# Second mixture of experts: the first layer's products in Strassen's scheme, by half layers

### What does this kernel compute?

```
# attention: q, k, v (2, 8, 1152, 64), queries pooled in pairs -> x (1152, 512)
# first mixture: each row goes to one of 8 experts, 288 slots per expert
# second mixture: N, D, E, F = 1152, 512, 8, 1024
logits = x @ w_gate
P = np.exp(logits - logits.max())
for _ in range(8):
    P /= P.sum(1, keepdims=True) + 1e-09
    P /= P.sum(0, keepdims=True) + 1e-09
    P *= N / E
out = np.zeros((N, D), dtype=np.float32)
for e in range(E):
    h = np.maximum(x @ w1[e], 0.0)     # 1152x512 by 512x1024
    ye = h @ w2[e]                     # 1152x1024 by 1024x512
    out += P[:, e:e + 1] * ye
```

### What was edited?

The experts of the second mixture are worked in units of half the hidden width (512), sixteen units in all. The first unit is plain: the same matmuls of 384 columns as before. In the other fifteen the first layer is done in Strassen's scheme (Winograd's form): x is a 2 x 2 grid of blocks (half of D, half of the tokens), and so is the half layer's weight, and seven block products, of sums of blocks, stand for eight. One `quad` makes the seven products for 128 rows of each half of the weight block and 288 tokens of each half: 7 x 2 x 3 matmuls of 288 columns; a unit has four quads. The sums over tokens (T1 to T4) are made once on VectorE and kept split. The sums of weight blocks (S1 to S4) are made per unit on GpSimd, and seven factors in place of four blocks are split by ScalarE and GpSimd. Some products add up in PSUM; the rest is added by VectorE, partly from PSUM to PSUM, ahead of the ReLU. Each unit then runs the second layer for all 9 tiles of tokens with 12 matmuls of 512 columns each, so that VectorE adds twice as often to the accumulator. To make room, in attention the raw keys have one buffer in place of two, and queries, output rows and small tables are moved or share memory.

```diff
-        kraw = [rawf[:, u * S:(u + 1) * S] for u in (0, 1)]
+        kraw = rawf[:, 0:S]
+        qraw = rawf[:, S:S + 2 * Q].rearrange("p (two r) -> p two r", two=2)
+        assert Q * 2 == S
...
-        hs = [acts[:, HB + i * FC * TG:HB + (i + 1) * FC * TG].rearrange("p (f n) -> p f n", f=FC) for i in (0, 1)]
+        hs = [acts[:, HB + i * LF * N:HB + (i + 1) * LF * N].rearrange("p (l n) -> p l n", l=LF) for i in (0, 1)]
...
+        HN, QN, UF = N // 2, N // 4, FF // 4
+        NF, FW = 7, 2 * UF
+        A11, S2, S3, S1, A12, A22, S4 = range(NF)
+        PLAIN = {(0, 0): A11, (0, 1): A12, (1, 0): S1, (1, 1): A22}
...
+        PC11, PU2, PU3, PC22, PC21, PC12 = 0, 1, 2, 5, 6, 7
+        PB0 = (5, 6, 7, 1, 0, 2, 3, 5, 6)
+        PB = (1, 0, 2, 3, 5, 6, 7, 5, 6)
+        TILES0 = tuple(range(NT))
+        TILES = (0, 1, 5, 2, 3, 4, 6, 7, 8)
+        QUADS = ((0, 0), (1, 0), (0, 1), (1, 1))
...
                 if g >= 2:
-                    sp.wait_ge(ks_done if g > 2 else k0_done, 2 * (g - 2) if g > 2 else NC)
-                sp.dma_start(kraw[u], kg[g]).then_inc(k_loaded[u], 16)
+                    sp.wait_ge(ks_done, 2 * (g - 1))
...
+            def load_unit(e, u, U):
+                if not isinstance(U, int):
+                    sp.wait_ge(s_done, 4 * U - 4)
+                sp.wait_ge(w1_lo, pieces(U))
+                load_rw1(e, u)
+                sp.wait_ge(w2_lo, LF * U)
+                load_rw2(e, u)
...
+            def factor_lo(done, x, src):
+                pool.wait_ge(w1_hi, done)
+                pool.tensor_tensor(w1f[1][:, x, :, :], src, w1f[0][:, x, :, :].bitcast(F32),
+                                   ALU.subtract).then_inc(w1_lo, 1)
+
+            def factors_lo(U):
+                for x in range(NF):
+                    factor_lo(pieces(U) + x + 1, x, factor(x))
+            def second_lo(U):
+                for l in range(LF):
+                    pool.wait_ge(w2_hi, LF * U + l + 1)
+                    pool.tensor_tensor(w2f[1][:, l, :], rw2[:, l, :], w2f[0][:, l, :].bitcast(F32),
+                                       ALU.subtract).then_inc(w2_lo, 1)
+
+            def factor_sums(U):
+                b11, b12, b21, b22 = [rw1[:, k, 2 * j:2 * j + 2, :] for k in (0, 1) for j in (0, 1)]
+                pool.wait_ge(rw1_loaded, 32 * U + 32)
+                pool.tensor_tensor(factor(S1), b21, b22, ALU.add).then_inc(s_done, 1)
+                pool.tensor_tensor(factor(S3), b11, b21, ALU.subtract).then_inc(s_done, 1)
+                pool.wait_ge(s_done, 4 * U - 3)
+                pool.tensor_tensor(factor(S2), factor(S1), b11, ALU.subtract).then_inc(s_done, 1)
+                pool.wait_ge(s_done, 4 * U - 1)
+                pool.tensor_tensor(factor(S4), b12, factor(S2), ALU.subtract).then_inc(s_done, 1)
+
+            def plain_lo():
...
+            with pool.Fori(1, E) as e:
+                second_lo(2 * e - 1)
+                factor_sums(2 * e)
+                factors_lo(2 * e)
+                second_lo(2 * e)
+                factor_sums(2 * e + 1)
+                factors_lo(2 * e + 1)
...
+            def second_hi(U, ls):
+                for l in ls:
+                    if l == 0:
+                        act.wait_ge(rw2_loaded, 32 * U + 32)
+                        if isinstance(U, int) and U == 0:
+                            act.wait_ge(y_ready, DC * E)
+                        else:
+                            act.wait_ge(y2_ready, NT * U)
+                    split_hi(w2f[0][:, l, :], rw2[:, l, :], w2_hi)
+
+            def factors_hi(U):
+                s0 = 4 * U - 4
+                act.wait_ge(rw1_loaded, 32 * U + 32)
+                split_hi(w1f[0][:, A11, :, :], rw1[:, 0, 0:2, :], w1_hi)
+                act.wait_ge(s_done, s0 + 3)
+                split_hi(w1f[0][:, S2, :, :], rsum[:, 2, :, :], w1_hi)
+                split_hi(w1f[0][:, S3, :, :], rsum[:, 1, :, :], w1_hi)
+                split_hi(w1f[0][:, S1, :, :], rsum[:, 0, :, :], w1_hi)
+                split_hi(w1f[0][:, A12, :, :], rw1[:, 0, 2:4, :], w1_hi)
+                split_hi(w1f[0][:, A22, :, :], rw1[:, 1, 2:4, :], w1_hi)
+                act.wait_ge(s_done, s0 + 4)
+                split_hi(w1f[0][:, S4, :, :], rsum[:, 3, :, :], w1_hi)
+
...
+            def relu_hi(to, bank):
+                nc.scalar.activation(to, psum[:, bank, 0:QN], ACT.Relu).then_inc(h2_hi, 1)
+
+            def quad(U, q):
+                i, h = QUADS[q]
+                n = quads(U) + q
+                c1, c2 = slice(h * QN, (h + 1) * QN), slice(HN + h * QN, HN + (h + 1) * QN)
+                act.wait_ge(p_done, 7 * n + 1)
+                nc.scalar.activation(p1, psum[:, PC11, 0:QN], ACT.Copy).then_inc(p1_copied, 1)
+                if q < 2:
+                    second_hi(U, (2 * q, 2 * q + 1))
+                act.wait_ge(c_added, 3 * n + 1)
+                relu_hi(hs[0][:, 2 + i, c2], PC22)
+                act.wait_ge(p_done, 7 * n + 5)
+                relu_hi(hs[0][:, i, c1], PC11)
+                act.wait_ge(c_added, 3 * n + 2)
+                relu_hi(hs[0][:, 2 + i, c1], PC21)
+                act.wait_ge(c_added, 3 * n + 3)
+                relu_hi(hs[0][:, i, c2], PC12)
+
+            def unit(U, last=False):
+                for q in range(4):
+                    quad(U, q)
                 if not last:
-                    for f in range(FC):
-                        hi_w2(E + e + 1, f, DC * E + NT * (e + 1))
-
-            expert2(0, False, True)
+                    factors_hi(U + 1)
+
...
+            def relu_lo(n, k, l, cols, bank):
+                dve.wait_ge(h2_hi, 4 * n + k)
+                nc.vector.scalar_tensor_tensor(hs[1][:, l, cols], psum[:, bank, 0:QN], 0.0,
+                                               hs[0][:, l, cols].bitcast(F32), ALU.max,
+                                               ALU.subtract).then_inc(h2_done, 1)
+
+            def quad(U, q):
+                i, h = QUADS[q]
+                n = quads(U) + q
+                c1, c2 = slice(h * QN, (h + 1) * QN), slice(HN + h * QN, HN + (h + 1) * QN)
+                dve.wait_ge(p1_copied, n + 1)
+                dve.wait_ge(p_done, 7 * n + 2)
+                nc.vector.tensor_tensor(u2, psum[:, PU2, 0:QN], p1, ALU.add).then_inc(u_done, 1)
+                dve.wait_ge(u_done, 2 * n + 1)
+                dve.wait_ge(p_done, 7 * n + 3)
+                nc.vector.tensor_tensor(u3, psum[:, PU3, 0:QN], u2, ALU.add).then_inc(u_done, 1)
+                dve.wait_ge(u_done, 2 * n + 2)
+                dve.wait_ge(p_done, 7 * n + 4)
+                nc.vector.tensor_tensor(psum[:, PC22, 0:QN], psum[:, 3, 0:QN], u3, ALU.add).then_inc(c_added, 1)
+                relu_lo(n, 1, 2 + i, c2, PC22)
+                relu_lo(n, 2, i, c1, PC11)
+                dve.wait_ge(p_done, 7 * n + 6)
+                nc.vector.tensor_tensor(psum[:, PC21, 0:QN], psum[:, PU3, 0:QN], u2, ALU.add).then_inc(c_added, 1)
+                dve.wait_ge(p_done, 7 * n + 7)
+                nc.vector.tensor_tensor(psum[:, PC12, 0:QN], psum[:, 3, 0:QN], u2, ALU.add).then_inc(c_added, 1)
+                relu_lo(n, 3, 2 + i, c1, PC21)
+                relu_lo(n, 4, i, c2, PC12)
+
...
+            TERMS = ((0, 0), (0, 1), (1, 0))
+
...
+            def project(U, i, tile, bank):
+                for l in range(LF):
+                    if i == 0:
+                        pe.wait_ge(w2_lo, LF * U + l + 1)
+                    for a, z in TERMS:
+                        last = mm(psum[:, bank, :], hs[a][:, l, tile * P:(tile + 1) * P], w2f[z][:, l, :],
+                                  start=(l == 0 and (a, z) == (0, 0)), stop=(l == LF - 1 and (a, z) == (1, 0)))
+                last.then_inc(y2_ready, 1)
+
...
+            def from_tokens(j, h, half):
+                at = h * HN + half * QN
+                return lambda z, cc: xts[z][:, 2 * j + cc, at:at + QN]
+
+            def from_t1(half):
+                return lambda z, cc: t1s[z][:, 2 * cc + half, :]
+
+            def from_sums(ts, half):
+                return lambda z, cc: ts[z][:, cc, half * QN:(half + 1) * QN]
+
+            def product(bank, x, i, src, adds=False):
+
+                for cc in (0, 1):
+                    for a, z in TERMS:
+                        last = mm(psum[:, bank, 0:QN], w1f[a][:, x, cc, i * P:(i + 1) * P], src(z, cc),
+                                  start=(not adds and cc == 0 and (a, z) == (0, 0)),
+                                  stop=(cc == 1 and (a, z) == (1, 0)), skip_group_check=adds)
+                last.then_inc(p_done, 1)
+
+            def quad(U, q):
+                i, h = QUADS[q]
+                n = quads(U) + q
+                opening = isinstance(U, int) and U == 1 and q == 0
+
+                def factor_ready(x):
+                    if q == 0:
+                        pe.wait_ge(w1_lo, pieces(U) + x + 1)
+
+                factor_ready(A11)
+                if not opening:
+                    pe.wait_ge(h2_done, 4 * n - 2)
```

(189 more changed lines are left out.)

289 lines of the change are left out of this document (166 added, 123 removed).

### Where does the old version spend its time?

One profiled execution on the slowest core, in us unless ns is written; L12 is line 12 of the kernel. 1 busy time (PEld: TensorE's weight loads), 2 busy tenths in 40 slices (PEclk: granted clock), 3 DMA queues, 4 the chain that ended last, 5 costly groups with the idle time before them and its releaser, 6 DMA issues.

```text
span 1324.8 us, 20935 instructions
## 1 busy us (share of the span) xinstructions
PE 1291.6 (97%) x7696; PEld 1211.0 (91%) x7696; DVE 503.8 (38%) x1311; ACT 505.8 (38%) x1051; POOL 502.4 (38%) x424
## 2 busy tenths in 40 slices
PE   7999999959999999999999999999999999999998
PEld 6999999959999999888999999999999999999997
DVE  8999999942222222155222222222222222222221
ACT  6877777756654653113113113113113113113110
POOL 6555567349886775015005005005005005005000
PEclk9999999979999999999999999999999999999999
DMA  4364423146775554002002002002002002100000
GB/s 137 108 191 142 147 93 131 41 162 201 214 181 178 164 163 155 1 1 96 32 1 95 32 0 95 32 0 95 32 0 95 32 0 95 32 0 0 24 24 18
DMA packets 63745, 107.23 MB, mean 81 GB/s; under 512 B 6694, under 2 KB 21862, under 8 KB 63680
## 3 DMA queue, kind: packets, MB, share of 16 engines
q1 hardware_dynamic: 59088, 97.29, 22.2%
q10 hardware_dynamic: 2816, 4.72, 2.1%
q0 software_dynamic: 1776, 4.37, 0.9%
HBM read 94.92 MB, written 11.81 MB: 81 GB/s over the span
## 4 chain that ended last, share of the span: by engine, by line
PE 93%; DVE 3%; ACT 1%; DMA 1%; issue 1%; POOL 1%; POOLq 0%; DVEq 0%; ACTq 0%
PE psum L1289 37%; PE psum L1302 30%; PE psum L1321 8%; PE psum L1141 6%; PE psum L1151 6%; PE psum L1166 5%; PE psum L1184 1%; DMA raw<-in_moe_w_dram 1%; DVE raw L791 1%; PE psum L1278 1%; DVE acts L800 0%; POOL wsplit L492 0%; DMA raw<-in_k_dram 0%; PE psum L1251 0%; ACT wsplit L575 0%
## 5 line engine op out<-in xcount | busy, mean ns | idle before, releaser
L1289 PE MATMUL psum<-acts,wsplit 128*128 128x384 f32 (+1 forms) x3072 | 516.3, 328 | 0.8 <-DVE acts L993 0.6
L1289 PEld LDWEIGHTS psum<-acts,wsplit 128*128 128x128 f32 x3072 | 509.5, 189 | 3.1 <-POOL wsplit L492 0.9
L1302 PE MATMUL psum<-wsplit,acts 128*128 128x512 f32 x1728 | 397.2, 390 | 0.0
L1302 PEld LDWEIGHTS psum<-wsplit,acts 128*128 128x128 f32 x1728 | 323.7, 188 | 66.0
L492 POOL TENSOR_TENSOR wsplit<-raw,wsplit 128x512 fp32r<-128x512 f32 x128 | 162.3, 1291 | 492.0 <-ACT wsplit L575 492.0
L701 ACT ACTIVATE acts<-psum 128x384 fp32r<-128x384 f32 (+1 forms) x256 | 120.3, 470 | 560.4 <-PE psum L1289 560.4
L999 DVE SCALAR_TENSOR_TENSOR acts<-psum,acts 128x384 fp32r<-128x384 f32 (+1 forms) x256 | 136.1, 533 | 353.2 <-ACT acts L701 353.0
L497 POOL TENSOR_TENSOR wsplit<-raw,wsplit 128x512 fp32r<-128x512 f32 x128 | 161.2, 1298 | 110.8 <-ACT wsplit L575 110.8
L575 ACT ACTIVATE wsplit<-raw 128x512 fp32r<-128x512 f32 (+1 forms) x259 | 155.5, 623 | 80.2 <-PE psum L1302 75.0
L575 ACT ACTIVATE acts<-psum 128x384 fp32r<-128x384 f32 (+2 forms) x304 | 120.3, 448 | 114.6 <-PE psum L1321 55.5
L1108 DVE SCALAR_TENSOR_TENSOR x<-psum,pr,x 128x512 f32<-128x512 f32 x63 | 47.3, 751 | 293.2 <-PE psum L1302 293.2
(11 more groups left out here) (136 smaller groups left out, 604.8 us busy)
## 6 DMA issues: line engine op xcount, KB each, us to landing
raw<-in_moe_w_dram SPq DMA_DIRECT2D x64, 1024.0 KB, 5.4
raw<-in_k_dram SPq DMA_DIRECT2D x15, 576.0 KB, 6.6
small<-in_q_dram SPq DMA_DIRECT2D x15, 576.0 KB
raw<-in_v_dram SPq DMA_DIRECT2D x16, 288.0 KB
slots_in<-zero SPq DMA_DIRECT2D x3, 1536.0 KB, 8.6
x<-slots_in ACTq DMA_DIRECT2D x7, 576.0 KB, 5.7
out_dram<-zero SPq DMA_DIRECT2D x3, 768.0 KB, 6.5
raw<-in_k_dram SPq DMA_DIRECT2D x3, 96.0 KB, 4.0
```

Source lines behind the costliest of these rows:

```text
L1289: last = mm(psum[:, f % HBANKS, 0:w], w1s[a][:, c, f * P:(f + 1) * P], src[z][:, c, cols], start=(c == 0 and (a, z) == (0, 0)), stop=(c == ...
L1302: last = mm(psum[:, bank, :], hs[a][:, f, t0:t0 + P], w2s[z][:, f, :], start=(i == 0), stop=(i == 3 * FC - 1))
```

### How long did it take before?

| | before |
|---|---|
| time, median of 3 runs | 1328.07 us (1326.29 to 1328.63) |
| profiled execution: its own time | 1326.58 us |
| its span in the profile | 1324.8 us |
| PE busy | 1291.6 us (97%) |
| PE weight loads busy (overlap PE) | 1211.0 us (91%) |
| DVE busy | 503.8 us (38%) |
| ACT busy | 505.8 us (38%) |
| POOL busy | 502.4 us (38%) |
| granted TensorE clock, mean | 0.993 |

### What did the forecast say?

The prediction took TensorE to bound the second mixture. From 1328 us it took off 43 us for the first layers and added 5 us of waits between quads, giving 1290 us, with a range of 1282 to 1306.

### Faster or slower?

The kernel now needs 3.0% less time.

The changed kernel takes 1287.02 us (median of 4 runs, 1286.11 to 1288.81) against 1327.8 us in the same comparison: a ratio of 0.9696, with a 95% interval of 0.9679 to 0.9713. That is 40.8 us less.

What follows compares the result with a forecast made beforehand.

Steps and rivals of the forecast that it cites:

- TensorE bounds the second mixture: Second mixture: TensorE's stretches follow one another without a gap, so whatever it saves there comes off the end.
- 43 us for this: First layers of the second mixture: 5.7 us saved for an expert, over 7.5 experts 43 us.
- The price of narrow matmuls: First layer in the scheme: 288-column matmuls 133.3 ns apart cost more per column, so 43 us saved, not 47 us.
- The second layer: Second layer of the experts: its count of matmuls doesn't change.
- Waits between quads: Quad borders: the next first product waits for C11's bank, 0.1 to 0.2 us on 45 borders, about 5 us.
- The outcome that the prediction named as the strongest on the other side: Quads: evacuation chain takes 6.5 us, not 5.5, in each of 60, 54 us more, about 1339 us; chance of slower 0.05.

### Why was the prediction right?

**The main cause.** The prediction said that TensorE bounds the second mixture and that what it saves there comes off the end. It does: from the start of that mixture TensorE waits 0.9 us in all before and 3.75 us after, in one standstill, and the gain is its work alone. The first layer of a half-width unit takes 22.31 us in the scheme (168 matmuls of 288 columns, 132.8 ns apart) and took 25.26 us before (144 of 384 columns, 175.4 ns apart). Fifteen units make 44.3 us, and the prediction had 43 us for this. With one product of each quad made twice, so that there are eight again, the kernel took 1333.98 us, 47.0 us more than with seven and 6.7 us more than the kernel before took in the same comparison. By estimate that is 3.6 us for the narrower matmuls and some 5 us for the standstill in the opening, less 2 us for the new layout. With half-width units but no scheme it took 1325.18 us, 2 us under the kernel before, so the rebuilt schedule brings almost nothing by itself.

**The price of narrow matmuls.** The prediction took the distance of 288-column matmuls from the first mixture, 133.3 ns, and so counted less than the eighth that the scheme saves on paper. That held: seven eighths of 25.26 us would be 22.10 us, and the unit takes 22.31 us. The reduction to 288 columns gives back 15 x 0.21 = 3 us.

**The second layer.** It was taken as unchanged. It is: 24.50 us for 108 matmuls, 227 ns each, as before. VectorE adds to the accumulator twice as often, 126 times 751 ns, but each addition hides behind 2.7 us of matmuls.

**Waits between quads: the term that was wrong.** A quad is seven products, and the next quad's first product waits for the PSUM bank of C11, one of the four blocks that a quad computes. The prediction put 0.1 to 0.2 us of wait on 45 borders between quads, 5 us in all, and gave as the reason that C11's bank comes free 5.5 us into a quad of 5.6 us. The reason does not carry the term: a bank that is free at 5.5 us leaves no wait in a quad of 5.6 us. The trace has none of these waits. From 500 us to the end, PE waited once, in the opening (total us, times, longest us):

```profile
PE psum L1527 <- ACT small L799: 3.7, 1, 3.7
```

The timelines of VectorE and ScalarE in a quad that starts near 909.68 us and ends near 915.23 us show the chain, from the fourth product to the addition for C22 (L1347), to the two high parts (L930), to the two low parts (L1331):

```profile
913.05 0.47 DVE L1347 TENSOR_TENSOR psum<-psum,raw 128x288 f32<-128x288 f32 x1 [0.33 <-PE psum L1699]
914.00 0.82 DVE L1331 SCALAR_TENSOR_TENSOR acts<-psum,acts 128x288 fp32r<-128x288 f32 x2 [0.48 <-ACT acts L930]
```

```profile
913.55 0.71 ACT L930 ACTIVATE acts<-psum 128x288 fp32r<-128x288 f32 x2 [1.42 <-DVE psum L1347]
```

Two operations in a row overlap (two in 0.71 and 0.82 us, each 0.41 and 0.45 us long) and a hand-over between engines costs 0.03 to 0.04 us. So the bank is free at 914.82, 5.14 us into the quad, with 0.41 us to spare. Behind the fourth product, 3.2 us into the quad, four operations end to end give 3.2 + 0.46 + 0.41 + 0.46 + 0.46 = 5.0 us, and 0.15 us on top was enough. The prediction's own durations give 5.0 us as well; what the other 0.5 us of its 5.5 were, it does not say.

But the concern had its reason. With two more additions on the chain, which made it 0.75 us longer, the kernel took 1308.76 us, 21.7 us more, though VectorE was busy for only 4.50 of a quad's 6.02 us. The outcome that the prediction named as the strongest on the other side, every quad at the pace of a longer chain, is a real mechanism of this kernel and lies less than half a microsecond of latency away. Its price was set too high, though: the waits came at the 45 borders inside units and not in all 60 quads, as the last quad of a unit is followed by the second layer (5.69 us from its start to that, where the quads ahead of it took 5.93 to 6.06).

**What was not seen: the opening.** The prediction had no term for the first unit, into which the gate and the token sums are laced. ScalarE's in-order queue had the split of the token sum T1, which waits for three VectorE sums of 1.3 to 2.0 us, ahead of the evacuation that TensorE waited for. TensorE stood still for 3.75 us, and after that its granted clock was 0.71 and 0.65 in two windows of 5.2 us together; in windows of 0.5 us it is 0.50, the level of 1.2 GHz, from 528.5 to 531.5 us. This fits the section "What's actually happening" of the Trainium skill's page "TensorE: Matmul & The Clock Gate", which has the clock fall to half when TensorE has been idle; the trace agrees, with 0.50 behind the standstill. The low clock cost 1.6 us on top of the 3.75. Before, TensorE waited 0.47 us twice in the balancing, which is gone, so the first unit lost 4.4 us against the plain half expert of before. With that split put one block later and nothing else changed, the kernel took 1281.63 us, 5.4 us less, with waits of 0.26 and 0.42 us in place of 3.75 and the clock at 1.00.

**Why the total agreed.** That the forecast of 1290 us was only 3 us off is in part luck, because two misses nearly cancel: the 5 us of waits between quads did not come, and the 4.4 us of the opening, which no term had, did. The units brought 1.3 us more than the 43 us of the forecast. By stretches of the two profiles, the units bring -44.3 us, the first plain half and the gate +4.4 us, and the rest -0.7 us; unrounded, that is the 40.5 us by which the spans differ. The account closes from the other end as well: 1325.18 us for plain units, less 44.3 us, is 1280.9 us, and the scheme without the standstill took 1281.63 us.

### What carries over to other kernels?

Where TensorE has no gaps, a scheme that trades matmuls for additions pays by the measured distance between matmuls of the new width, read from a stretch of the same kernel that has that width, if the chain of evacuations fits in the time of the products and not only its sum of busy times. Judge the chain by latency: put one more operation on it and see. When a setup step is slipped into an engine's in-order queue, look at what stands behind it: a split that nobody needed yet cost 5.4 us by standing ahead of an evacuation that TensorE waited for.

### What did the runs show of the hardware?

- A standstill costs more than its length. TensorE idled for 3.75 us and then ran at a granted clock of 0.71 and 0.65: 12 matmuls in 3.18 us instead of 2.1, and 8 in 1.92 instead of 1.4 us, 1.6 us on top. The kernels with the doubled product and with the two additions had the same standstill, and behind it 8 matmuls in 2.62 us at 0.50.
- The clock also fell where TensorE had not stood still. With plain units and no scheme, 12 matmuls of 384 columns took 3.75 us instead of 2.2, at a granted clock of 0.54, right behind 18 matmuls of 8 columns with no idle time before or between. The kernel with the doubled product (3.6 us for the 12, 0.50 in most of them) and the one with the two additions (3.68 us, 0.56) did the same at this place. In the profiles of the kernels before and after, and of the one with the later split, the clock there was 1.00. What decides between the two stays open; some 1.5 us of a time can hang on it.
- The distance between successive fp32r matmuls, each with its weight load, is not in proportion to the columns: 133 ns at 288, 175.4 ns at 384, 227 ns at 512. That is 13, 15 and 14 ns above the columns at 2.4 GHz. The Trainium skill's "TensorE: Matmul & The Clock Gate", section "Back-to-back issue gap", gives N/2.4 + 2.5 ns for a matmul by itself, 122.5 ns at 288; the measurement is 10 ns longer and decides.
- VectorE and GpSimd slowed one another when both worked from SBUF. In the changed kernel the token sums (two SBUF operands, 128 x 1152) took 1.35 us each from 537 us on, where GpSimd was idle, and 1.95 to 1.99 us from 521 to 530 us, where GpSimd ran as well (the first one, at 519.8 us, took 1.35 us beside it, which stays open). GpSimd's splits, four in 9.56 us, took 2.39 us in place of 1.3:

```profile
521.55 1.99 DVE L1277 TENSOR_TENSOR x<-x,acts 128x1152 f32<-128x1152 f32 x1
539.42 1.35 DVE L1277 TENSOR_TENSOR x<-x,acts 128x1152 f32<-128x1152 f32 x1
```

```profile
519.80 9.56 POOL L648 TENSOR_TENSOR wsplit<-raw,wsplit 128x512 fp32r<-128x512 f32 x4 [14.65 <-ACT wsplit L691]
```

```profile
911.69 2.55 POOL L648 TENSOR_TENSOR wsplit<-raw,wsplit 128x512 fp32r<-128x512 f32 x2 [3.04 <-ACT wsplit L691]
```

  The same GpSimd instruction beside VectorE's additions from PSUM in a quad (last row) took 1.28 us, two in 2.55. The Trainium skill's "GPSIMD Engine Reference", section "1. Specifications", says that GpSimd shares its SBUF interfaces with VectorE and contends with instructions that have two SBUF inputs; the trace agrees, but for that first sum.
